# The entry and the exit of the last network: four rearrangements in a three-stage kernel

### What does this kernel compute?

```python
def _moe_ref(x, expert_emb, tau, w1, w2):
    ...
    gate_w = probs[np.arange(N), expert_idx]
    for e in range(E):
        mask = expert_idx == e
        h = np.maximum(x[mask] @ w1[e], 0.0)
        out[mask] = gate_w[mask, None] * (h @ w2[e])
    return out

def _moe2_ref(x, w_a, w_b, w_out):
    a = x @ w_a
    b = x @ w_b
    return a * b @ w_out
```

### Which lines change?

Four things are rearranged, all in the last network.

1. The product `gate2` is made by VectorE at the start of the second quad and no longer ahead of the first one; ScalarE waits for it in `results`, where it first uses it, and no longer ahead of the first quad.
2. For the first pass, the token sum `T4` is staged in `part3` and no longer in the spare columns behind `yT`, which the last copy of `yT` may still write. With that, the splits that need only the first two thirds of `yT` (`T3`, `B22`, `T4`) stand ahead of the copy of the last third on ScalarE, and the low parts on VectorE stand in the new order of `FIRST_LOW`.
3. The last quad takes a third projection, ahead of its last two products; the tail is one projection shorter.
4. The last h block has buffers of its own and not a slot of the ring of three.

The core of the diff (the declarations of the operand buffers, and places that only follow a renamed helper, are left out):

```diff
@@ -200,7 +201,7 @@
     cursor[0] = arena
     HELD = 15
     held = [sb(f"held{i}", [P, U]) for i in range(HELD)]
-    h2_hi, h2_lo = [None] * RING, [None] * RING
+    h2_hi, h2_lo = [None] * (RING + 1), [None] * (RING + 1)
     h2_hi[0] = sb("h2_hi0", [P, U], fp32r)
     assert cursor[0] <= w2_at
     wout_hi = sb("wout_hi", [P, FB2, DM], fp32r, at=w2_at)
...
@@ -217,9 +218,15 @@
     wab_lo = [sb(f"wab_lo{i}", [P, 10, P], fp32r, at=w1_lo_at + 4 * 20 * P * i + 4 * 10 * P) for i in range(2)]
     h2_hi[2], h2_lo[2] = sb("h2_hi2", [P, U], fp32r), sb("h2_lo2", [P, U], fp32r)
     assert cursor[0] <= w1_raw_at
+    h2_hi[RING] = sb("h2_hi3", [P, U], fp32r, at=direct_at + 4 * 5 * U)
+    h2_lo[RING] = sb("h2_lo3", [P, U], fp32r)
     wab_raw = [sb(f"wab_raw{i}", [P, 11, P], at=w1_raw_at + 4 * 11 * P * i) for i in range(2)]
     spare = sb("spare", [P, U])
-    mixed = [yT[:, 0, TOKENS:], yT[:, 1, TOKENS:], spare[:, :], yT[:, 2, TOKENS:]]
+    mixed_late = [yT[:, 0, TOKENS:], yT[:, 1, TOKENS:], spare[:, :], yT[:, 2, TOKENS:]]
+    mixed_first = mixed_late[:3] + [part3[:, :]]
+
+    def mixed(p):
+        return mixed_late if p else mixed_first
     assert cursor[0] <= nc.sbuf_usable_end, cursor[0]
 
     def banks(name, n):
...
@@ -310,15 +317,15 @@
     S1, S2, A0, A1, A2, V1, V2, S3, DIFF, S4 = range(10)
     B11, B21, B22, B31, B32 = range(5)
     T1, T2, T3, T4 = range(4)
-    FIRST_LOW = [B11, B21, 5 + T1, 5 + T2, B31, B32, 5 + T3, 5 + T4, B22]
+    FIRST_LOW = [B11, 5 + T1, B21, 5 + T2, 5 + T3, B22, 5 + T4, B31, B32]
     LATER_LOW = [B11, B21, B22, B31, B32, 5 + T1, 5 + T2, 5 + T3, 5 + T4]
-    direct_at = {B11: (0, 0), B21: (1, 0), B22: (1, 1), B31: (2, 0), B32: (2, 1)}
+    operand_at = {B11: (0, 0), B21: (1, 0), B22: (1, 1), B31: (2, 0), B32: (2, 1)}
 
     def low_count(p, which):
         return 9 * p + (LATER_LOW if p else FIRST_LOW).index(which) + 1
 
     def y_cols(p, which, of):
-        k, half = direct_at[which]
+        k, half = operand_at[which]
         return of[:, k, (2 * p + half) * U:(2 * p + half) * U + U]
 
 
...
@@ -330,6 +337,7 @@
 
     order = [(u, f) for u in range(C) for f in range(FB2)]
     taken = [[] if n == 0 else [n - 1] for n in range(FB2)] + [[2 * i + FB2 - 1, 2 * i + FB2] for i in range(QUADS - FB2)]
+    taken[-1].append(taken[-1][-1] + 1)
     tail = list(range(taken[-1][-1] + 1, C * FB2))
     home, free, made_in = {}, list(range(HELD)), {}
     for n in range(QUADS):
...
@@ -338,6 +346,9 @@
             home[uf], made_in[uf] = free.pop(0), (n, half)
         for s in taken[n]:
             free.append(home[order[s]])
+
+    def h2_at(s):
+        return s % RING if s + 1 < C * FB2 else RING
 
     def held_ready(s):
         n, half = made_in[order[s]]
...
@@ -814,18 +825,18 @@
                 keep_y(j, 0, begin)
                 act.wait_ge(y_copied, j * KM + 2)
                 direct_high(0, B11)
+                mixed_high(0, T1)
                 keep_y(j, 1, begin)
                 act.wait_ge(y_copied, j * KM + 3)
                 direct_high(0, B21)
-                mixed_high(0, T1)
                 mixed_high(0, T2)
+                mixed_high(0, T3)
+                direct_high(0, B22)
+                mixed_high(0, T4)
                 keep_y(j, 2, begin)
                 act.wait_ge(y_copied, j * KM + 4)
                 direct_high(0, B31)
                 direct_high(0, B32)
-                mixed_high(0, T3)
-                mixed_high(0, T4)
-                direct_high(0, B22)
 
         for t in range(TB):
             x1_high(0, t)
...
@@ -845,13 +856,15 @@
             act.wait_ge(product_done, n * PRODUCTS + after)
             if n:
                 act.wait_ge(combined, (n - 1) * MADE + holder)
+            elif to is part3:
+                act.wait_ge(x2l, low_count(0, 5 + T4))
             act.activation(to[:, :], of[:, :], ACT.Copy).then_inc(kept, 1)
 
         def h2_high(s):
             act.wait_ge(combined, held_ready(s))
-            if s >= RING:
+            if RING <= s and h2_at(s) < RING:
                 act.wait_ge(o_done, s - RING + 1)
-            act.activation(h2_hi[s % RING][:, :], held[home[order[s]]][:, :], ACT.Copy).then_inc(h2h, 1)
+            act.activation(h2_hi[h2_at(s)][:, :], held[home[order[s]]][:, :], ACT.Copy).then_inc(h2h, 1)
 
         def result(u, t):
             if u:
...
@@ -860,12 +873,12 @@
                            scale=gate2[:, u * B + t:u * B + t + 1]).then_inc(o_ready[t], 1)
 
         def results(u):
+            act.wait_ge(row_ready, 1)
             act.wait_ge(o_done, u * FB2 + FB2)
             for t in (0, 2):
                 result(u, t)
 
         wout_high(0)
-        act.wait_ge(row_ready, 1)
         for n in range(QUADS):
             p, f = divmod(n, FB2)
             alpha = bank[alpha_of(n)]
...
@@ -892,11 +905,11 @@
             if f == FB2 - 1 and p + 1 < SLOTS:
                 act.wait_ge(product_done, n * PRODUCTS + AFTER_R21)
                 mixed_high(p + 1, T4)
-            h2_high(taken[n + 1][0] if n + 1 < QUADS else tail[0])
+            h2_high(taken[n + 1][0] if n + 1 < QUADS else taken[n][2])
+        h2_high(tail[0])
+        results(tail[0] // FB2 - 1)
         for s in tail[1:]:
             h2_high(s)
-            if (s - 1) % FB2 == FB2 - 1:
-                results((s - 1) // FB2)
         for t in (0, 2):
             act.wait_ge(last_done[t], 1)
             result(C - 1, t)
...
@@ -1210,6 +1223,8 @@
             product(n, p, alpha, V2, B31).then_inc(product_done, 1)
             if len(taken[n]) > 1:
                 project(taken[n][1])
+            if len(taken[n]) > 2:
+                project(taken[n][2])
             pe.wait_ge(combined, n * MADE + MADE_C22)
             product(n, p, gamma, S4, B22)
             product(n, p, gamma, DIFF, B32).then_inc(product_done, 1)
...
@@ -1574,20 +1589,19 @@
                 wab_low(0, 1)
                 dve.wait_ge(y_copied, j * KM + 2)
                 mix(0, T1)
+                low_part(0, B11)
                 dve.wait_ge(y_copied, j * KM + 3)
                 mix(0, T3)
                 mix(0, T2)
-                low_part(0, B11)
-                dve.wait_ge(y_copied, j * KM + 4)
+                low_part(0, 5 + T1)
                 mix(0, T4)
                 low_part(0, B21)
-                low_part(0, 5 + T1)
                 low_part(0, 5 + T2)
+                low_part(0, 5 + T3)
+                low_part(0, B22)
+                low_part(0, 5 + T4)
                 low_part(0, B31)
                 low_part(0, B32)
-                low_part(0, 5 + T3)
-                low_part(0, 5 + T4)
-                low_part(0, B22)
 
         dve.wait_ge(norm_ready, 1)
         link(dve.tensor_scalar(r["inv"][:, :], r["norm"][:, :], 1e-6, tau_sb[:, 0:1], ALU.add, ALU.mult))
...
@@ -1619,6 +1633,7 @@
             dve.tensor_scalar(out_sb[:, t, :], bank[4 + t][:, 0:DM], gate2[:, u * B + t:u * B + t + 1], None, ALU.mult).then_inc(o_ready[t], 1)
 
         def results(u):
+            dve.wait_ge(row_ready, 1)
             dve.wait_ge(o_done, u * FB2 + FB2)
             for t in (1, 3):
                 result(u, t)
...
@@ -1649,13 +1664,14 @@
 
         def h2_lower(s):
             dve.wait_ge(h2h, s + 1)
-            dve.tensor_tensor(h2_lo[s % RING][:, :], held[home[order[s]]][:, :], h2_hi[s % RING][:, :].bitcast(fp32), ALU.subtract).then_inc(h2l, 1)
+            dve.tensor_tensor(h2_lo[h2_at(s)][:, :], held[home[order[s]]][:, :], h2_hi[h2_at(s)][:, :].bitcast(fp32), ALU.subtract).then_inc(h2l, 1)
 
         wout_low(0)
-        dve.wait_ge(placed_loaded, 16)
-        dve.tensor_tensor(gate2[:, :], placed[:, :, 1], placed[:, :, 1], ALU.mult).then_inc(row_ready, 1)
         for n in range(QUADS):
             p, f = divmod(n, FB2)
+            if n == 1:
+                dve.wait_ge(placed_loaded, 16)
+                dve.tensor_tensor(gate2[:, :], placed[:, :, 1], placed[:, :, 1], ALU.mult).then_inc(row_ready, 1)
             if n:
                 c12(n - 1)
                 h_second(n - 1)
...
@@ -1668,10 +1684,10 @@
                 low_part(p + 1, 5 + T1)
                 low_part(p + 1, 5 + T2)
             c22(n)
+            if len(taken[n]) > 1:
+                h2_lower(taken[n][1])
             if n + 2 < QUADS:
                 mix_weights(n + 2)
-            if len(taken[n]) > 1:
-                h2_lower(taken[n][1])
             if taken[n] and taken[n][0] % FB2 == FB2 - 1:
                 results(taken[n][0] // FB2)
             if p + 1 < SLOTS and 2 <= f < 6:
...
@@ -1684,13 +1700,13 @@
             if f == FB2 - 1 and p + 1 < SLOTS:
                 low_part(p + 1, 5 + T3)
                 low_part(p + 1, 5 + T4)
-            h2_lower(taken[n + 1][0] if n + 1 < QUADS else tail[0])
+            h2_lower(taken[n + 1][0] if n + 1 < QUADS else taken[n][2])
+        h2_lower(tail[0])
+        results(tail[0] // FB2 - 1)
         c12(QUADS - 1)
         h_second(QUADS - 1)
         for s in tail[1:]:
```

(23 more changed lines are left out.)

### What does the profiler show before the change?

The page is one execution under the profiler, slowest core; times in us unless marked ns, Lnnn a source line. Parts: engine busy times, 40 slices in busy tenths (PEclk is TensorE's granted clock), DMA queues, the critical chain, the costliest instruction groups (busy, mean ns, idle before and its releaser), DMA issues.

```text
span 809.7 us, 14770 instructions
## 1 busy us (share of the span) xinstructions
PE 783.3 (97%) x5244; PEld 709.6 (88%) x5245; DVE 527.5 (65%) x922; ACT 379.7 (47%) x720; POOL 143.5 (18%) x209
## 2 busy tenths in 40 slices
PE   5999999799999999997999999999999999999998
PEld 4899997699999999996888888888888888888897
DVE  6788887756453554555788778666766766676442
ACT  4777774546453544444444445433443443344232
POOL 5544441413223232100000001100200100010011
PEclk9999999799999999999999999999999999999999
DMA  9677761555442452520111111201201110120011
GB/s 226 177 200 203 199 205 49 153 197 175 175 153 81 156 185 88 192 81 21 41 53 44 40 40 49 69 21 40 79 25 34 60 59 20 40 79 20 0 40 40
DMA packets 60096, 77.05 MB, mean 95 GB/s; under 512 B 12785, under 2 KB 49678, under 8 KB 58894
## 3 DMA queue, kind: packets, MB, share of 16 engines
q1 hardware_dynamic: 55694, 65.37, 26.8%
q0 software_dynamic: 4352, 11.04, 4.3%
HBM read 66.92 MB, written 9.48 MB: 94 GB/s over the span
## 4 chain that ended last, share of the span: by engine, by line
PE 93%; DVE 2%; ACT 2%; issue 1%; DMA 1%; POOL 0%; ACTq 0%; DVEq 0%
PE sums L1172 9%; PE high_banks L1172 9%; PE sums L1112 9%; PE low_banks L1101 6%; PE scores L1101 6%; PE scores L1165 6%; PE scores L1166 6%; PE scores L1164 6%; PE low_banks L1164 5%; PE low_banks L1166 5%; PE low_banks L1165 5%; PE high_banks L1112 4%; PE scores L939 3%; PE sums L955 3%; PE high_banks L928 3%; PE sums L946 2%
## 5 line engine op out<-in xcount | busy, mean ns | idle before, releaser
L647 POOL DMA_INDIRECT out<-out_sb,placed x24 | 24.8, 1031 | 452.6 <-ACT out_sb L859 446.8
L848 ACT ACTIVATE part<-scores 128x512 f32<-128x512 f32 x72 | 43.1, 598 | 129.6 <-DVE part L1643 86.4
L1530 DVE TENSOR_TENSOR wab_lo<-wab_raw,wab_hi 128x640 fp32r<-128x640 f32 x72 | 59.0, 820 | 13.0 <-ACT wab_hi L782 13.0
L854 ACT ACTIVATE h_hi<-held 128x512 fp32r<-128x512 f32 x72 | 43.4, 626 | 48.9 <-DVE held L1639 36.3
L1652 DVE TENSOR_TENSOR h_lo<-held,h_hi 128x512 fp32r<-128x512 f32 x72 | 49.3, 686 | 20.9 <-ACT h_hi L854 20.9
L1514 DVE SCALAR_TENSOR_TENSOR h_lo<-low_banks,h_hi 128x432 fp32r<-128x432 f32 x32 | 19.3, 605 | 56.1 <-ACT h_hi L769 55.8
L782 ACT ACTIVATE wab_hi<-wab_raw 128x640 fp32r<-128x640 f32 x72 | 52.6, 732 | 1.9 <-DVE wab_raw L1525 1.9
L1164 PE MATMUL low_banks<-direct_hi,wab_hi 128*128 128x512 f32 x132 | 51.8, 392 | 1.1 <-issue 1.0
L848 ACT ACTIVATE part<-low_banks 128x512 f32<-128x512 f32 x36 | 21.6, 599 | 65.0 <-DVE part L1643 39.0
L1166 PE MATMUL low_banks<-direct_hi,wab_lo 128*128 128x512 f32 x132 | 51.9, 393 | 0.0
L1165 PE MATMUL low_banks<-yT_lo,wab_hi 128*128 128x512 f32 x132 | 51.8, 392 | 0.0
(11 more groups left out here) (261 smaller groups left out, 2189.6 us busy)
## 6 DMA issues: line engine op xcount, KB each, us to landing
wab_raw<-in_wab SPq DMA_DIRECT2D x36, 384.0 KB, 3.6
w_raw<-in_w SPq DMA_DIRECT2D x8, 1536.0 KB, 6.3
w_raw<-in_w SPq DMA_DIRECT2D x32, 384.0 KB, 4.7
tok<-in_tok SPq DMA_DIRECT2D x48, 192.0 KB, 3.2
qk_all<-in_chan SPq DMA_DIRECT2D x48, 192.0 KB, 3.3
xd<-xst SPq DMA_DIRECT2D x24, 192.0 KB, 1.9
wout_raw<-in_wout SPq DMA_DIRECT2D x1, 1536.0 KB, 6.7
wout_raw<-in_wout SPq DMA_DIRECT2D x1, 768.0 KB, 4.3
```

Of the source, the lines that this page charges most:

```text
L647: pool.indirect_dma_start(out=out, out_offset=bass.IndirectOffsetOnAxis(ap=placed[:, u * B + t, 0:1].bitcast(i32), axis=0), in_=out_sb[:, ...
L848: act.activation(to[:, :], of[:, :], ACT.Copy).then_inc(kept, 1)
L854: act.activation(h2_hi[s % RING][:, :], held[home[order[s]]][:, :], ACT.Copy).then_inc(h2h, 1)
L1530: dve.tensor_tensor(wab_lo[n % 2][:, blocks, :], wab_raw[n % 2][:, 6 * part:6 * part + 5, :], wab_hi[n % 2][:, blocks, :].bitcast(fp32), A ...
```

### How fast was the old version?

| | us |
|---|---|
| three runs | 812.25, 812.77, 812.92 (median 812.77) |
| the profiled execution, its own time | 810.94 |
| its span in the profile | 809.7 |
| TensorE busy with matmuls | 783.3 (97% of the span) |
| VectorE, ScalarE, GpSimd busy | 527.5, 379.7, 143.5 |
| share of TensorE in the chain that ended last | 93% |

### What was expected?

TensorE, busy for 97% of the span, was taken to bound the kernel, so only its waits could be won: 5.7 us at the entry plus 0.6 and 0.6 us at the exit, 6.9 us, giving 805.9 us, range 804.6 to 807.8.

### Faster or slower?

The edit saved 1.1% of the run time.

| | before | whole change |
|---|---|---|
| timed with the first result | 812.85 us median of 4 runs (812.25 to 813.54) | 803.9 us median of 4 runs (802.58 to 805.48) |
| all runs of the study | 811.9 us median of 30 runs (810.09 to 813.71) | 804.6 us median of 8 runs (802.58 to 805.48) |
| profiled execution, its span | 810.94, 809.7 | 805.08, 803.8 |

The ratio with the first result is 0.989, 95% interval 0.9866 to 0.9915; repeated beside the experiments it was 0.9909 (0.9889 to 0.993). The two medians over all runs differ by 811.9 - 804.6 = 7.3 us.

The account below looks back on a forecast made before the run.

Parts of the forecast that it names:

- The entry: Start of the last network: fourth product near 376.3 instead of 380.63, eighth near 380.0 instead of 385.70; gain 5.7 us.
- The half clock: Entry, behind the pause: 0.50 granted from 380.6 to 383.3, six matmuls paced 0.43 instead of 0.23 us; avoided.
- The two parts at the entry: At the entry, moving gate2 ends ScalarE's wait and staging brings the low parts forward too; one sum of 5.7 us.
- The exit: Last quad and after: evictions' wait goes under the last two products, 0.6 us net; last h's own buffer, 0.6 us.
- Behind both places TensorE runs without gaps, so all of it should reach the end: Behind entry and exit TensorE has no gaps, so the whole 6.9 us should show at the kernel's end.
- The way to the other side: First two quads: VectorE falls behind, the clock falls again; gives back 5 to 8 us, about 813.5; chance of slower 0.02.

### Why was the prediction wrong in its range and right in its main mechanism?

The main cause of the measured gain is that TensorE no longer stands still, and then runs at half clock, at the entry of the last network. Before, ScalarE waited for the product `gate2`, which VectorE made behind all the low parts of the first pass, and only then copied `part1`, without which the fourth product could not start. The entry is counted from the start of the last matmul of the expert stage to the start of the eighth product (V1 and T4) of the first quad. With the whole change it took 7.41 us instead of 12.89, which is 5.5 of the 7.3 us that the last network got shorter in the first pair of traces. Moving `gate2` alone shortened the entry to 8.41 us and the kernel to 806.9 us, from 811.8.

- **The entry was forecast to gain 5.7 us.** Measured 5.48 and 5.71 us in two traces of the changed kernel against one of before. The eighth product was to start near 380.0 and no longer at 385.70; it started at 381.71, but the last network began 1.49 us later in that trace. Within that, the step from the last matmul of the expert stage to the first product took 0.37 us more than before (1.71 against 1.34 us from start to start), and the first three products ran without the short gap ahead of the second one. The close hit is in part luck: with the entry as it was before, two other traces (only the exit changed, only the swap on VectorE) took 13.96 and 13.05 us, and against those the gain is 5.6 to 6.8 us.
- **The half clock was counted as part of the pause, rightly.** Before, the granted clock was 0.50 from 380.6 to 383.3, right behind 3.77 us without a matmul, and six matmuls filled 2.7 us; with the change it is 1.00 and 13 fit. From the start of the fourth product to the start of the eighth it took 5.07 us before and 3.57 us after. With only `gate2` moved, where TensorE waits 0.64 us ahead of the fourth product but keeps its clock, it took 3.69 us: 1.4 us came from the clock and 0.1 us from starting again behind a wait. How much it is differs between executions of the same code: with only the exit changed, the slow spacing of 0.43 us lasted over four products and that stretch took 6.15 us. The Trainium skill, "TensorE: Matmul & The Clock Gate", section "What's actually happening", says that the number of slow matmuls at the start of one and the same kernel varies from run to run; the traces show the same behind a pause (6, 7 and 12 slow matmuls in three executions with the same entry). Its section "Wait — 56ns, not 53.3ns?" gives 426.7 ns from start to start at 512 columns at the low clock and 215.7 ns at the high one. The traces agree on the first with 0.43 us; at full clock they show 0.23 us, more than the page's figure.
- **The two parts at the entry were treated as one sum, with the staging as a small addition.** They replace each other. With the staging and new order of splits alone, `gate2` unmoved, the entry was 8.01 us and the kernel took 805.3 us: the splits ahead of `gate2` moved under the last matmuls of the expert stage and `gate2` with them. Alone the two are worth 4.5 and 4.9 us of the entry, together 5.5. The sum was right because it was worked out for both at once, from one list of starts.
- **The exit was forecast to gain 1.2 us.** Measured 0.99 and 1.01 us, and 0.95 us with the exit alone. Both waits went as said (0.76 us for the evictions, 0.46 us for the last h). The projection ahead of the last products waits 0.16 us for its h where 0.3 was forecast, and starts again at a slower spacing; but the second projection behind the last quad, for whose low part VectorE first combines and multiplies that quad's last h, starts 0.37 us after the matmul before it, where 0.17 is usual. The forecast has no term for that.
- **"Behind both places TensorE runs without gaps, so all of it should reach the end" is the step that failed in the sum.** The first half is wrong: at 632.47, between the two places, there was a further wait of TensorE for the low part of an h, and it cost 0.5 us. The diff removes it with a swap of two calls on VectorE (the low part of the second h now stands ahead of the mixing of weights), to which the prediction gave no term. With the swap alone the wait is gone, and the time between the eighth products of the first and the last quad is 385.75 us, the same as with the whole change (385.71), against 386.58 before; the 0.3 us of this beyond the wait are scatter between executions. With the 0.5 us the sum would have been 7.4 us. The traces show 7.34 and 7.57, and since these hold 0.3 us of scatter in favour of the change, the nearness is in part luck.
- **The range failed at its starting point: it took the level of before from three runs.** They lay between 812.25 and 812.92, which looked like a level known to 0.3 us. Thirty runs of that kernel spread from 810.09 to 813.71 with a median of 811.9, and with a gap between 810.67 and 811.66; the three were all of the upper group. The step from the forecast 805.9 to the measured 803.9 us is then this: 0.9 us for the level, 0.5 us for the wait left out, and 0.7 us because the first four runs of the changed kernel lay below the median of all eight (804.6). The missing wait alone would have left 805.4 us, inside the range of 804.6 to 807.8. One source of the scatter is the seam between attention and expert stage, outside the change: in seven traces the expert stage ended between 372.31 and 374.74 us, late where the granted clock from 153 to 158 us was low (0.60) and early where it was 1.00. Measured over all runs the gain is 7.3 us, against 6.9 forecast and 8.95 in the first comparison; 1.6 us of the latter was the draw of the runs.
- **The way to the other side, VectorE falling behind in the first two quads, did not show with the whole change.** TensorE waits 0.69 us for `part3` in the first quad before and after, and nothing more till the last quad; the product `gate2`, at 385.94, fits in. With `gate2` moved alone there was a small form of it: in the second quad a copy on ScalarE waited 1.12 us for VectorE, and the seventh product, which needs that copy, began about 0.2 us late, at a granted clock of 1.00. The prediction's price for this way was off as well: giving back 5 to 8 us on 805.9 ends at 810.9 to 813.9 us, and 813.5 is its upper end, not its middle.

### What carries over to other kernels?

Look for the semaphore wait that stands on an engine ahead of work that does not need it: a small product (0.18 us) used at the eviction held up a copy used at once, and the cost was 3.8 us of pause and 1.4 us or more at half clock. Before two parts of a change are added up, ask whether each alone removes the same wait; here 4.5 and 4.9 gave 5.5. And when three runs of a kernel agree, that does not yet give its spread: cut both traces at starts of the same matmuls, and compare the stretch that the change touches.

### What did the runs show of the hardware that was not expected?

The time that TensorE spends at half clock after a pause differs between executions of the same instructions. At the start of the expert stage the granted clock was back at 1.00 by 153 us in two traces and averaged 0.60 to 0.88 over 153 to 158 us in the five others; the stage ended up to 2.4 us apart. The single runs say the same. Of the 26 runs of before beside the experiments, the ten fastest (810.09 to 810.67 us) all had a mean granted clock of 0.991 or 0.992 over their span, and 14 of the 16 others (811.66 to 813.71 us) had 0.987 to 0.989. The two groups' means are 2.0 us and 0.003 of full clock apart; as an estimate from these numbers, 0.003 of a span of 811 us is 2.4 us of work at full clock, as far as TensorE was busy, so the clock can account for the whole distance. What makes one execution get less of it stays open. At the entry of the last network, with nearly the same pause (3.77, 3.73 and 3.75 us in the three traces with the old entry), the entry took 12.89, 13.96 and 13.05 us. A pause shorter by 3 us (0.64 us with only the gate's product moved, 0.38 us with only the new staging and order of splits) left the granted clock at 1.00 in the 2.7 us behind it.
